# First dense tile's rows loaded to the 89th frequency, the last two frequencies' rows taken from SBUF, filler matmuls between

**Profile.** The page is one execution under the profiler, slowest core; times in us unless marked ns, Lnnn a source line. Parts: engine busy times, 40 slices in busy tenths (PEclk is TensorE's granted clock), DMA queues, the critical chain, the costliest instruction groups (busy, mean ns, idle before and its releaser), DMA issues.

```text
span 1678.8 us, 26726 instructions
## 1 busy us (share of the span) xinstructions
PE 1649.4 (98%) x9390; PEld 1589.0 (95%) x9390; DVE 1342.1 (80%) x2124; ACT 1191.1 (71%) x2265; POOL 484.4 (29%) x262
## 2 busy tenths in 40 slices
PE   9999999999799999999999999999999999999998
PEld 7899788888599999999999999999999999999998
DVE  5756899899678878887888888887888788888886
ACT  2344677677467777777777777777777777777776
POOL 0000000000034443443444444443344444443343
PEclk9999999999899999999999999999999999999999
DMA  8878679996611121111111121112111121112100
GB/s 205 255 239 284 202 211 309 283 289 176 176 41 45 45 69 46 45 45 55 52 45 44 49 66 45 45 45 59 49 45 45 50 64 45 45 45 60 47 20 15
DMA packets 158913, 167.70 MB, mean 100 GB/s; under 512 B 10432, under 2 KB 136924, under 8 KB 158780
## 3 DMA queue, kind: packets, MB, share of 16 engines
q1 hardware_dynamic: 158268, 165.75, 33.6%
q10 hardware_dynamic: 512, 0.25, 0.1%
HBM read 115.17 MB, written 50.79 MB: 99 GB/s over the span
## 4 chain that ended last, share of the span: by engine, by line
PE 95%; DMA 2%; issue 1%; DVE 1%; ACT 1%; SPq 0%; POOL 0%; POOLq 0%; ACTq 0%; DVEq 0%
PE f_ps L592 11%; PE o_ps L604 11%; PE f_ps L591 11%; PE f_ps L593 11%; PE o_ps L605 11%; PE o_ps L603 11%; PE a_ps L510 7%; PE b_ps L561 4%; PE x_ps L536 4%; PE x_ps L537 4%; PE x_ps L538 4%; PE y_ps L582 3%; PE y_ps L581 3%; DMA bd<-Bs 1%; PE a_ps L494 1%
## 5 line engine op out<-in xcount | busy, mean ns | idle before, releaser
L864 DVE SCALAR_TENSOR_TENSOR gf<-ng,oma,f_ps 128x390 f32<-128x390 f32 x1024 | 611.9, 619 | 161.3 <-ACT ng L708 153.3
L474 POOL TENSOR_TENSOR gl<-gf,gh 128x780 fp32r<-128x780 f32 x256 | 483.9, 1890 | 873.4 <-ACT gh L712 873.4
L708 ACT ACTIVATE ng<-f_ps 128x390 f32<-128x390 f32 x1024 | 501.7, 490 | 206.6 <-PE f_ps L593 191.4
L712 ACT ACTIVATE gh<-gf 128x780 fp32r<-128x780 f32 x512 | 438.6, 857 | 70.5 <-DVE gf L864 66.1
L591 PE MATMUL f_ps<-zh,wa 128*128 128x390 f32 x1024 | 351.7, 343 | 1.9 <-DVE zl L854 1.9
L592 PE MATMUL f_ps<-zl,wa 128*128 128x390 f32 x1024 | 350.0, 342 | 0.0
L604 PE MATMUL o_ps<-gl,wa 128*128 128x390 f32 x1024 | 349.2, 341 | 0.0
L593 PE MATMUL f_ps<-zh,wa 128*128 128x390 f32 x1024 | 349.0, 341 | 0.0
L605 PE MATMUL o_ps<-gh,wa 128*128 128x390 f32 x1024 | 348.5, 340 | 0.0
L603 PE MATMUL o_ps<-gh,wa 128*128 128x390 f32 x1024 | 345.3, 337 | 2.1 <-POOL gl L474 2.1
L869 DVE TENSOR_TENSOR gl<-gf,gh 128x780 fp32r<-128x780 f32 x256 | 248.9, 972 | 66.4 <-ACT gh L712 58.5
(11 more groups left out here) (61 smaller groups left out, 1855.0 us busy)
## 6 DMA issues: line engine op xcount, KB each, us to landing
xvb<-in_xv SPq DMA_DIRECT2D x64, 392.0 KB
fm<-dft SPq DMA_DIRECT2D x91, 256.0 KB, 3.1
bd<-Bs SPq DMA_DIRECT2D x91, 256.0 KB, 3.5
pq<-bd SPq DMA_DIRECT2D x124, 182.0 KB
spill<-sp_sb SPq DMA_DIRECT2D x72, 192.0 KB, 3.9
A<-spill SPq DMA_DIRECT2D x36, 384.0 KB, 5.2
xgb<-in_xg SPq DMA_DIRECT2D x64, 195.0 KB, 3.0
out<-ob SPq DMA_DIRECT2D x64, 195.0 KB, 2.1
```

The lines of the kernel that those rows point to most:

```text
L474: pool.tensor_tensor(gl[:, p % GP, :, 0:W], gf[p % FP][:, :, 0:W], gh[:, p % GP, :, 0:W].bitcast(F32), ALU.subtract).then_inc(gl_pool, 1)
L708: act.activation(ng[:, q % NR, 0:W], f_ps[:, q % FR, 0:W], ACT.Relu, scale=-1.0).then_inc(ng_ready, 1)
L712: act.activation(gh[:, p % GP, :, 0:W], gf[p % FP][:, :, 0:W], ACT.Copy).then_inc(gh_ready, 1)
L864: dve.scalar_tensor_tensor(gf[p % FP][:, q % 2, 0:W], ng[:, q % NR, 0:W], oma[:, j:j + 1], f_ps[:, q % FR, 0:W], ALU.mult, ALU.add).then_i ...
```

**Starting point.**

| what | value |
|---|---|
| time, median of 3 | 1681.81 us (1680.03 to 1682.69) |
| time of the profiled execution | 1680.55 us |
| span of the profile | 1678.8 us |
| TensorE busy, mean granted clock | 98%, 0.99 |
| VectorE, ScalarE, GpSimd busy | 80%, 71%, 29% |
| chain that ended last | TensorE 95%, DMA 2%, issue 1% |

**Task.**

```python
def attn(x, v, pos_emb, w1, w2):            # x, v: 2 x 12480 x 128
    h = (np.maximum(pos_emb @ w1, 0) @ w2) * np.exp(-0.01 * np.arange(S))[:, None]
    U, H = np.fft.rfft(x * v, n=2 * S, axis=1), np.fft.rfft(h, n=2 * S, axis=0)
    return x * np.fft.irfft(U * H, n=2 * S, axis=1)[:, :S]

def dense(z, w_in, w_out, alpha):           # z: 24960 x 128, 2048 hidden
    f = z @ w_in
    return (np.maximum(f, 0) + alpha * np.minimum(f, 0)) @ w_out
```

**Modification.** The evacuation of the last frequency goes to a slot of `Y` in place of `Bs`. The first tile's rows of k = 0 to 88 come from `bd` once those are stored, and the rows of k = 89 and 90 straight from the evacuated SBUF buffers: four small transfers from SyncE's queue, four from ScalarE's. The stores of k = 89 and 90 and the loads of tiles 1 and 2 follow. Two tables and two gates are loaded some frequencies earlier. For k = 0 and k = 90, where the imaginary input is zero, six of the twelve matmuls are left out. `keep_busy` adds 8, 24 and 7 matmuls whose result nobody reads, around the last inverse and `conv(0)`. In the first tile only, the next tile's steps move to later chunks: pair sum from 0 to 5, difference 4 to 7, `conv` 6 to 10, gate 8 to 12, high part 10 to 13, low part 12 to 14. The last low part goes from GpSimd to VectorE.

```diff
...
+def evacuated(k):
+    return Y[:, (k + 1) % 2, :, :] if k == K1 - 1 else Bs[:, k % 2, :, :]
+def load_late(eng, k, t):
+    for n in range(2):
+        row = 64 * t + 1 + n
+        eng.dma_start(pq[0][k:k + 1, t, :, n, :], evacuated(k)[row:row + 1, :, 0:D]).then_inc(pq_loaded[0], 16)
+def first_tile(i, late, j):
+    return late if i == 0 else j
 def weight_piece(s):
...
     def store_b(k):
-                     Bs[:, k % 2, :, :].rearrange("q r (b d) -> q (r b) d", b=B))\
+                     evacuated(k).rearrange("q r (b d) -> q (r b) d", b=B))\
     def reload(j):
...
-    for g in range(2):
-        load_table(g)
-    for i in range(2):
-        load_gate(i)
-    for k in range(K1 - 3, K1):
-        store_b(k)
+        if k in (K1 - 9, K1 - 7):
+            load_gate((k - K1 + 9) // 2)
+        if k in (K1 - 8, K1 - 6):
+            load_table((k - K1 + 8) // 2)
+    store_b(K1 - 3)
+    sp.wait_ge(b_evac, K1 - 1)
+    load_late(sp, K1 - 2, 0)
+    for p in range(2):
+        sp.wait_ge(b_stored[p], KTOT[p] * 16 - (16 if p == (K1 - 1) % 2 else 0) - (16 if p == (K1 - 2) % 2 else 0))
+    for t in range(2):
+        row = 64 * t + 1
+        sp.dma_start(pq[0][0:K1 - 2, t, :, 0:2, :], bd[0:K1 - 2, :, 0, row:row + 2, :]).then_inc(pq_loaded[0], 16)
+    sp.wait_ge(b_evac, K1)
+    load_late(sp, K1 - 1, 0)
+    store_b(K1 - 2)
+    store_b(K1 - 1)
...
-    for c in range(RINGS - 1):
+    for c in range(1, RINGS - 1):
...
-    for p in range(1, CHUNKS // 2, 2):
+    for p in range(1, CHUNKS // 2 - 1, 2):
...
-        product(x_re, cos, re, True, False)
-        product(x_re, sin, im_, False, True)
-        product(x_im, cos, im_, True, False)
+        only_real = k in (0, K1 - 1)
+        product(x_re, cos, re, True, only_real)
+        if not only_real:
+            product(x_re, sin, im_, False, True)
+            product(x_im, cos, im_, True, False)
-        product(x_im, neg, re, False, True).then_inc(x_ready, 1)
+        product(x_im, neg, re, only_real, True).then_inc(x_ready, 1)
+    def keep_busy(n):
+        for _ in range(n):
+            pe.matmul(o_ps[:, 1, 0:384], weight(W1H, 0), wa[0][:, 0:3, :], start=True, stop=True)
     def inverse(k):
...
     for s in range(K1 + 2):
+        if s == K1 + 1:
+            pe.wait_ge(w1l_ready, 3)
+            keep_busy(8)
+    keep_busy(24)
     def conv(i):
...
     def back(q):
-            pe.wait_ge(gl_pool if p % 2 else gl_dve, p // 2 + 1)
+            if p == CHUNKS // 2 - 1:
+                pe.wait_ge(gl_dve, p // 2 + 2)
+            else:
+                pe.wait_ge(gl_pool if p % 2 else gl_dve, p // 2 + 1)
...
     conv(0)
+    keep_busy(7)
     for q in range(CHUNKS + LAG):
...
-        if j == 6 and i + 1 < NT:
+        if j == first_tile(i, 10, 6) and i + 1 < NT:
...
     def evacuate_b(k):
-        if k >= 2:
+        if 2 <= k < K1 - 1:
-        act.activation(Bs[:, k % 2, :, :], b_ps[:, k % 2, :, :], ACT.Copy).then_inc(b_evac, 1)
+        act.activation(evacuated(k), b_ps[:, k % 2, :, :], ACT.Copy).then_inc(b_evac, 1)
+        if k >= K1 - 2:
+            act.wait_ge(b_evac, k + 1)
+            load_late(act, k, 1)
     def evacuate_filter(k):
...
-        if j == 10 and i + 1 < NT:
+        if j == first_tile(i, 13, 10) and i + 1 < NT:
...
     def pair_sum(c):
-        dve.wait_ge(pq_loaded[q], 32 * (c // RINGS + 1) + (32 if c // 2 == NG - 1 else 0))
+        dve.wait_ge(pq_loaded[q], 32 * (c // RINGS + 1) + (32 if c // 2 == NG - 1 else 0) + (128 if q == 0 else 0))
...
-        if q % 4 == 2:
+        if q % 4 == 2 or q == CHUNKS:
-            if j == 0:
+            if j == first_tile(i, 5, 0):
-            if j == 4:
+            if j == first_tile(i, 7, 4):
-            if j == 8:
+            if j == first_tile(i, 12, 8):
-            if j == 12:
+            if j == first_tile(i, 14, 12):
```

**Estimate beforehand.** The prediction took TensorE, busy for 98% of the span, to bound the kernel. Its terms, 6.3 + 1.9 + 1.0 + 0.9 - 0.6 = 9.5 us, led from 1681.8 to 1672.3 us, range 1668 to 1677.

**After the run.** Change in run time: +0.5%.

| kernel | median | range | ratio to before, 95% interval |
|---|---|---|---|
| before | 1680.64 us | 1680.03 to 1682.69 (5) | |
| changed | 1689.72 us | 1686.59 to 1691.39 (5) | 1.005, 1.0036 to 1.0064 |

The forecast of 1672.3 us missed by 17.4 us, and the time moved the other way. The profiled execution after has a span of 1687.9 us, 9.1 us more than before.

What follows compares the result with a forecast made beforehand.

Steps and rivals of the forecast that it cites:

- The first tile's two row loads, no longer issued together with four others, would land in 3 us, so that the first pair sum, VectorE's first step on these rows, comes 6.3 us earlier.: Before the first convolution: two row loads alone take 3 us, pair sum near 451.3 in place of 457.6, 6.3 us saved.
- The loads would be issued earlier, the last evacuation no longer waiting for a store.: After the last frequency's inverse: the 89th frequency's store, about 1 us earlier, lands at 448, then the row loads go.
- The two rows from SBUF would land no later than the rest.: First tile's loads: the two last rows, taken from SBUF, should land no later; no separate time was given.
- Filler keeps the full clock; 1.9 us saved on the first convolution.: First convolution: TensorE, kept busy, holds the full clock, which halves 3.7 us of matmul; 1.9 us saved.
- Six matmuls less for the first frequency; 1.0 us saved.: First frequency: it loses six matmuls; 1.0 us saved.
- VectorE takes the last low part; 0.9 us saved at the end.: End of the kernel: VectorE's 0.97 us replaces GpSimd's 1.83 us; 0.9 us saved.
- The second tile's late steps cost 0.6 us net.: Second tile's first chunk: last step two chunks later, TensorE may stall about 1.4 us; 0.6 us taken off in all.
- a way to no gain: First tile: loads wait for a slow store and take 4.5 us, clock halves, second tile stalls some 3 us; about 1680.5.

**Why the prediction was wrong.**

The main cause of the slowdown: the first tile's row loads now cover 89 frequencies, and a load whose first size is 89 moved on one of the 16 DMA engines, at a DMA share of 0.07 and 24 GB/s. From the issue of the loads to the first pair sum it took 18.4 us, where loads of 91 frequencies had taken 4.6 us. With the same rows cut into 88 and 1, and nothing else changed, the kernel took 1674.21 us, 15.5 us less than as changed and 6.4 us less than before. With only a cut into 89 and 2 put into the kernel before, it took 1694.64 us, 14.0 us more.

The Trainium skill ("DMA: Bandwidth & Descriptors", section "Why a DMA increments its semaphore by 16 and not by 1") states that a transfer uses the largest number of engines up to 16 that divides the slowest dimension (of a size over 1) of both its source and its destination; by that, an estimate from the page, 91 goes over 13, 88 over 11, 87 over 3 and 89 over 1. The traces agree where a load moved alone: 24 GB/s with 89 and 72 to 74 GB/s with 87. The semaphore updates in the traces agree for the other sizes: each load brings one update some 0.4 us after its issue ends and more as its data lands. For a tile's two loads of 91 rows, in the kernel before, that is 28 updates, or 2 x (1 + 13). For the first tile's loads cut into 88 and 3 it is 32, or 2 x (1 + 11 + 1 + 3), and for the cut into 89 and 2 it is 10, or 2 x (1 + 1 + 1 + 2).

Point by point:

- *The first tile's two row loads, no longer issued together with four others, would land in 3 us, so that the first pair sum, VectorE's first step on these rows, comes 6.3 us earlier.* This is the step that failed. The transfer was sized by its bytes and by what ran beside it (the trace shows eight issues in a row there, not six), not by how its first dimension divides. The measured change was a pair sum 8.6 us later (457.61 to 466.20). With the rows cut into 88 and 1 it was 4.25 us earlier (453.36): from issue to pair sum it then took 5.6 us, not 3, and this term stays too large by 2 us even when the loads are spread.
- *The loads would be issued earlier, the last evacuation no longer waiting for a store.* Right: issue at 447.83, where the forecast had the store that they wait for landing at 448, in place of 453.01, 5.2 us earlier.
- *The two rows from SBUF would land no later than the rest.* Not so. In the kernel as changed one of them was held up for 7.39 us at its issue, behind the loads of 89 rows. With the cut at 88 the same small transfers were issued in 0.57 to 0.59 us each and still landed last: the last packet from `bd` starts at 452.29 us, the last from `Y` at 452.70, and the pair sum waited for `Y`. That is some 0.4 us of the 5.6.
- *Filler keeps the full clock; 1.9 us saved on the first convolution.* Wrong as changed: the filler ended at 451.91, the convolution came 15.68 us later, and its clock was 0.50 (3.71 us of matmul), as before. With the cut at 88 the gap was 2.93 us; the convolution began at the full clock and fell to half in its second part (granted clock 1.00 up to 455.6 us and 0.50 from 455.9; three pairs of matmuls at 0.22 us, the last three at 0.43), so it took 2.8 us, some 1 us saved.
- *Six matmuls less for the first frequency; 1.0 us saved.* At the start it was more: there the clock before was 0.52 and the inverse that began at 186.02 us before began at 183.93, 2.1 us earlier. Part of that is the clock itself, 0.77 in place of 0.53 from 172 to 176 us. But one of the last inverses of that stage began at 441.51 against 441.32 before. The lead was gone by then. On the way the chain runs through stores of the second stage in both kernels, and ScalarE's wait for them between 290 and 345 us rose from 5.0 to 9.7 us. That the lead was lost to these stores is read from the waits and was not tested by a run. Nor is it lost in every execution: with the row loads cut into 87 and 2 and the same second stage, that stage ended 1.8 us earlier than with the cut at 88.
- *VectorE takes the last low part; 0.9 us saved at the end.* Right: from the end of the last gated chunk to the output's evacuation it took 3.32 us in place of 4.22.
- *The second tile's late steps cost 0.6 us net.* Near: from the first dense matmul to the last evacuation it took 1211.7 us against 1211.3, and with 0.9 us saved at its end, 1.3 us were lost at its start. With the cut at 88 that loss was 0.6 us. One wait of TensorE for the second tile's low part is there, 1.2 us, near the 1.4 that the forecast allowed for it.

The sum of the changed kernel closes: the first dense matmul starts 8.8 us later (464.61 to 473.38), the dense stage takes 0.4 us longer, together 9.1 to 9.2 us, and the span grew by 9.1. The forecast named a way to no gain, row loads waiting for a slow store with 4.5 us of transfer, and gave a slower kernel a chance of 0.03; it did not ask whether the transfer itself could become slower with fewer bytes.

With the rows cut into 88 and 1 the sum closes as well: the first dense matmul starts 5.2 us earlier than before (464.61 to 459.43) and the dense stage is 0.3 us shorter, 5.5 us of the span (1678.8 to 1673.3). So without the load of 89 the idea behind the change gains some 6 of the 9.5 us that were forecast.

**What to carry to other kernels.**

When a transfer's shape changes, look at the new first dimension as well as at its bytes: taking two rows off a load of 91 made it 14 us slower, and cutting one more row off it made it fast again. In a trace, a low and flat DMA share while everybody waits (here 0.07 was one engine of 16, 0.20 three) points to this. A filler held TensorE's clock only for a while after it ended: a gap of 2.93 us behind it cost half of the convolution its full clock, and gaps of 5.87 us (row loads cut into 87 and 2) and 15.68 us (as changed) all of it. So its length hangs on the slowest transfer that it covers.

**What the runs showed of the hardware that was not expected.**

- Transfers that SyncE issues behind a load on one engine can be held up already at their issue: 4.45 us for the second load of 89 rows and 7.39 us for a load of 1 KB, where each of these issues took at most 0.9 us once the load was spread. SyncE's next stores were issued only at 461.12 us, so they left late as well. Two small loads that ScalarE issued at 448.42 and 449.01 us took 0.56 us each.
- One engine moved 24 GB/s and three moved 72 to 74 GB/s: the rate grew in proportion.
- The clock can fall while TensorE is working: with the cut at 88 it idled for 2.93 us after the filler, ran the first half of the convolution at the full clock (granted 1.00) and then fell to half (0.50).

Chain of the changed kernel with the cut at 88, where the durations of equal pairs of matmuls show it:

```profile
451.82 2.93 issue
454.75 0.43 PE y_ps L615 x2
455.19 0.22 PE y_ps L616 x2
455.41 0.22 PE y_ps L615 x2
455.63 0.22 PE y_ps L616 x2
455.86 0.37 PE y_ps L615 x2
456.23 0.43 PE y_ps L616 x2
456.65 0.43 PE y_ps L615 x2
457.08 0.43 PE y_ps L616 x2
```
